# ScalarE's order at one change of layer, and the PSUM bank of the last half block, in an attention and two-MLP kernel

## The diff under test

In `from_two_to_one`, on ScalarE, `snap_u2(n)` moves ahead of `round_in(w)` (the high part of four quarters of the next block's weights) and `sig11(k + 1)` (a sigmoid). In the very last output block, the second half goes into `x_bank` of the group before, and TensorE no longer waits for VectorE ahead of it. VectorE reads the half from there.

```diff
                 for half in range(2):
                     cols = slice(half * DM // 2, (half + 1) * DM // 2)
-                    pe.wait_ge(y_added, n + half - 1)
-                    passes(o_ps[:, (n + half) % 2, cols],
+                    if half == 0:
+                        pe.wait_ge(y_added, n - 1)
+                    passes(o_ps[:, n % 2, cols] if half == 0 else x_bank[LAST[k - 1] % 2][:, 0:DM // 2],
                            [((gh[:, t, f, toks], gl[:, t, f, toks]), (vh[:, f, cols], vl[:, f, cols])) for f in range(FG)]
                            ).then_inc(y_ready, 1)
...
                 snap_p1(n)
                 sig12(k)
                 hi12(k)
+                snap_u2(n)
                 round_in(w)
                 sig11(k + 1)
-                snap_u2(n)
                 round_in_sums(w)
                 snap_u3(n)
...
                     dve.wait_ge(y_added, n - OB2 + 1)
-                    vec.tensor_tensor(part, o_ps[:, (n + half) % 2, half * DM // 2:(half + 1) * DM // 2], part, ALU.add
+                    value = o_ps[:, n % 2, 0:DM // 2] if half == 0 else x_bank[LAST[k - 1] % 2][:, 0:DM // 2]
+                    vec.tensor_tensor(part, value, part, ALU.add
                                       ).then_inc(y_added, 1)
```

## What the kernel has to compute

```python
gate = 1.0 / (1.0 + np.exp(-(x @ w_gate)))
val = x @ w_val
x = gate * val @ w_out                      # first MLP, d_ff 1536
h = x @ w_in
g = h * (1.0 / (1.0 + np.exp(-1.702 * h)))
return g @ w_out2                           # second MLP, d_ff 2048
```

## Where the time went without the edit

| what | value |
|---|---|
| time, median of 3 runs (lowest to highest) | 898.77 us (898.66 to 900.21) |
| the profiled execution: its time / its span | 898.44 us / 896.7 us |
| PE busy (TensorE matmul) | 887.9 us, 99% |
| POOL busy (GpSimd) | 694.3 us, 77% |
| DVE busy (VectorE) | 522.9 us, 58% |
| ACT busy (ScalarE) | 480.6 us, 54% |
| granted TensorE clock | full in all 40 slices |
| PE in the chain that ended last | 98% |

### Its profile

How to read it: one execution, slowest core, us unless ns; L and a number is a source line. 1 busy time by engine, 2 the same in 40 slices (tenths; PEclk the granted TensorE clock), 3 DMA queues, 4 the chain that set the end, 5 groups by cost and what they waited for, 6 DMA issues and landing times.

```text
span 896.7 us, 17622 instructions
## 1 busy us (share of the span) xinstructions
PE 887.9 (99%) x6572; PEld 831.3 (93%) x6572; DVE 522.9 (58%) x961; ACT 480.6 (54%) x964; POOL 694.3 (77%) x551
## 2 busy tenths in 40 slices
PE   8999999999999999999999999999999999999998
PEld 6878899999999999999898899999998999989897
DVE  5767545455555455566666445455656666666666
ACT  5777754554445455445555455544545554545542
POOL 5679989998779999758787869998758887566551
PEclk9999999999999999999999999999999999999999
DMA  8877112222221222222221122422221212132111
GB/s 323 259 231 216 54 61 71 71 70 73 71 62 59 70 72 71 71 71 71 71 72 53 66 72 71 141 72 71 71 71 53 89 48 94 48 117 96 48 48 71
DMA packets 26724, 80.39 MB, mean 90 GB/s; under 512 B 2960, under 2 KB 3216, under 8 KB 26640
## 3 DMA queue, kind: packets, MB, share of 16 engines
q1 hardware_dynamic: 26640, 79.28, 27.5%
HBM read 74.55 MB, written 4.72 MB: 88 GB/s over the span
## 4 chain that ended last, share of the span: by engine, by line
PE 98%; ACT 1%; DMA 1%; issue 0%; DVE 0%; SPq 0%; ACTq 0%; DVEq 0%
PE o_ps L412 39%; PE d_ps L422 7%; PE d_ps L425 7%; PE d_ps L424 7%; PE s_ps L422 6%; PE s_ps L425 6%; PE s_ps L424 6%; PE t_ps L422 3%; PE t_ps L424 3%; PE t_ps L425 3%; PE o_ps L385 2%; PE o_ps L405 1%; PE t_ps L358 1%; PE d_ps L337 1%; PE t_ps L397 1%; PE d_ps L345 1%
## 5 line engine op out<-in xcount | busy, mean ns | idle before, releaser
L1227 DVE TENSOR_TENSOR att<-o_ps,att 128x512 f32<-128x512 f32 (+1 forms) x245 | 152.4, 625 | 112.7 <-PE o_ps L412 110.2
L1473 POOL TENSOR_TENSOR w_lo<-w_sum,w_hi 128x1024 fp32r<-128x1024 f32 x60 | 144.1, 2402 | 69.8 <-ACT w_hi L750 69.8
L1468 POOL TENSOR_TENSOR w_lo<-w_raw,w_hi 128x768 fp32r<-128x768 f32 x60 | 110.9, 1848 | 42.2 <-ACT w_hi L746 42.2
L422 PE MATMUL d_ps<-xs_hi,w_hi 128*128 128x384 f32 x360 | 120.5, 335 | 0.0
L425 PE MATMUL d_ps<-xs_hi,w_lo 128*128 128x384 f32 x360 | 120.4, 335 | 0.0
L424 PE MATMUL d_ps<-xs_lo,w_hi 128*128 128x384 f32 x360 | 120.3, 334 | 0.0
L1486 POOL TENSOR_TENSOR v_lo<-v_raw,v_hi 128x1024 fp32r<-128x1024 f32 x42 | 100.8, 2400 | 20.9 <-ACT v_hi L754 20.9
L412 PE MATMUL o_ps<-v_hi,g_lo 128*128 128x512 f32 x290 | 112.9, 389 | 0.0
L412 PE MATMUL o_ps<-v_lo,g_hi 128*128 128x512 f32 x290 | 112.8, 389 | 0.0
L412 PE MATMUL o_ps<-v_hi,g_hi 128*128 128x512 f32 x290 | 112.6, 388 | 0.1
L1447 POOL TENSOR_TENSOR w_sum<-w_raw 128x256 f32<-128x256 f32 x120 | 88.4, 737 | 23.4 <-PE t_ps L425 20.2
(11 more groups left out here) (122 smaller groups left out, 2048.5 us busy)
## 6 DMA issues: line engine op xcount, KB each, us to landing
v_raw<-in_w_out_dram SPq DMA_DIRECT2D x42, 512.0 KB, 3.5
w_raw<-in_w_gate_val_dram SPq DMA_DIRECT2D x36, 512.0 KB, 3.6
w_raw<-in_w_in_dram SPq DMA_DIRECT2D x24, 512.0 KB, 3.5
vw<-in_v_win_dram SPq DMA_DIRECT2D x16, 390.0 KB, 4.4
vt<-in_v_tok_dram SPq DMA_DIRECT2D x16, 320.0 KB, 4.1
qk<-in_q_t_dram SPq DMA_DIRECT2D x16, 288.0 KB, 3.5
qk<-in_k_t_dram SPq DMA_DIRECT2D x16, 288.0 KB, 4.6
out_dram<-att SPq DMA_DIRECT2D x17, 256.0 KB, 4.4
```

The source lines that it names most:

```text
L422: pe.matmul(bank, wh[:, w, cols], xh[:, x, c, :], start=(start and c == 0), stop=False, skip_group_check=True)
L1227: vec.tensor_tensor(part, value, part, ALU.add).then_inc(y_added, 1)
L1468: gp.tensor_tensor(w_lo[b % 2][:, A11:A22 + 1, :], w_raw[b % 2][:, R11:R22 + 1, :], w_hi[b % 2][:, A11:A22 + 1, :], ALU.subtract).then_inc ...
L1473: gp.tensor_tensor(w_lo[b % 2][:, S1:S4 + 1, :], w_sum[b % 2][:, S1:S4 + 1, :], w_hi[b % 2][:, S1:S4 + 1, :], ALU.subtract).then_inc(ws_re ...
```

## Timing with the edit

New time over old: 0.9981, so close to no change.

The kernel after takes 897.32 us (median of 22 runs, 896.41 to 898.82), beside 899.17 us for the kernel before in the same comparison. The ratio is 0.9981, with a 95% interval of 0.9975 to 0.9988, which is 1.1 to 2.2 us less. One of the 22 runs of the kernel before took 1570.24 us and is not in the ratio; the other 21 lie between 897.52 and 900.21 us. The profiled execution took 897.07 us, its span is 895.4 us, and the span of before is 896.7 us.

What follows compares the result with a forecast made beforehand. TensorE, busy 99% of the span, was taken to bound the kernel. Gains of 1.23 us at the transition and 0.23 us in the last block sum to 1.46 us, so 898.77 becomes 897.3 us, range 896.5 to 898.4.

Steps and rivals of the forecast that it cites:

- The idle time at the transition, 1.23 us: TensorE's wait ahead of p7: with the copy placed first, p7 starts at 502.23 in place of 503.46, 1.23 us earlier.
- The delay of the weights, about 0.38 us, without a new wait: On ScalarE at the transition: weights about 0.38 us later, read three output blocks and two products later, no new wait.
- The last half block, 0.23 us: Last block, 0.28 us of idle: second half starts at 892.91 in place of 893.14, last addition and store 0.23 us earlier.
- both gaps together: TensorE's idle at the transition and in the last block: 1.23 + 0.23 = 1.46 us, 0.16%, and no more.
- The way to end slower: First group's second block: late GpSimd low parts stall TensorE over 1.46 us, about 899.5 us; 0.04 for over 0.2% slower.

## Review

### Why the prediction was right, and which term was small

The prediction was 897.3 us with a gain of 1.46 us. Measured were 897.32 us and a gain of 1.85 us, with an interval of 1.1 to 2.2; the trace shows 1.68.

**The main cause.** TensorE bounds the kernel and no longer stands still at the one transition from the second MLP to the first. There it makes the products p6, p5 and p7 in this order; p6 and p7 add to one running sum, and ScalarE must copy it out between them. In the kernel before, TensorE idled for 1.23 us ahead of p7, because ScalarE had a copy of weights and a sigmoid in its list ahead of that copy. With ScalarE's order changed alone, the kernel took 897.97 us beside 898.94, and the stretch from p5's first matmul to the first output block fell from 3.41 to 2.08 us, exactly as with the full change. With the copy put between the two, that stretch was 2.54 us, and with the copy one step later than before it was 4.77 us. When ScalarE comes to the copy sets when TensorE goes on.

**The idle time at the transition, 1.23 us.** Right. The copy was forecast to run as soon as p6 had ended, and p7 to follow p5 in the stream. The copy starts 0.04 us after p6's end, and p7 starts 0.17 us after p5's last matmul. ScalarE's copy had been ready in the kernel before, too, and stood behind other work. The Trainium skill, page "TensorE: Matmul & The Clock Gate", section "Architectural detail: the array is 16× 32×32, not 1× 128×128", says that ScalarE takes its instructions strictly in order. The trace agrees: p6 had ended at 501.35 in the kernel before, and the copy started only at 502.84, behind the sigmoid. For 0.36 us of that time ScalarE itself stood idle, since the sigmoid's input was not there before VectorE had made it, and the copy that was ready could not pass it.

**The delay of the weights, about 0.38 us, without a new wait.** Right in effect, short in size, and wrong on the place. Measured from p6's last matmul, the weights start 0.74 us after it in place of 0.24, so 0.50 us later: ScalarE now waits 0.13 us longer, for the end of p6, and then comes the copy, which holds the weights back by 0.37 us (502.06 - 501.69). The wait was not in the forecast. The forecast put the block that reads them three output blocks and two products later, but by the program six output blocks and two products lie between. GpSimd's low part of them ends at 504.83 in the kernel after (502.98 + 1.85), and the first product of that block starts at 513.92, with 9.1 us to spare. The 387.60 us from the first output block to the last one stayed at 387.58.

**The last half block, 0.23 us.** It was forecast that TensorE starts the second half earlier by the time for which it had waited for VectorE. Right for the idle time. The second half starts 0.72 us after the first (891.87 - 891.15) in place of 0.94 (893.14 - 892.20), so 0.22 us earlier. With this part alone the stretch from the last block to the last addition fell from 1.96 to 1.62 us, while the timed runs (898.95 beside 898.94 us) can't tell it from nothing. The stores gave nothing: from the last addition to the end of the span it is 2.57 us with the half block alone and 2.54 in the kernel before.

**The term that was left out.** The sum took an idle stretch at its length, and the forecast said that both gaps together hold no more than 1.46 us. But the matmuls right behind a gap start further apart, as the kernel before shows: p7 takes 1.14 us from its first matmul to the first output block, and 1.04 us without the gap, of which 0.08 us is the first matmul alone (the next starts 0.25 us after it, in place of 0.17). In the last half block the six matmuls start over 0.70 us behind the wait and over 0.60 without it. With the copy put between the weights and the sigmoid the idle time was only 0.38 us, and p7 still took 1.12 us, 0.08 more than without a gap, so this cost hardly shrank with the length. Why the matmuls start so was not tried. Two stretches at 0.10 us make 0.20 us, and 1.46 + 0.20 = 1.66 us, beside the 1.68 us of the traces. That the forecast time fell within 0.02 us of the measured one is luck: the time of before that it was taken from (898.77) is 0.40 us under the 899.17 of the larger comparison, and the forecast gain was 0.39 us under the measured one.

**The way to end slower** was that GpSimd gets the weights later and TensorE then waits at the second block. It did not come true: the low part was ready 9.1 us ahead of that block, and the kernel after has no such wait.

### What to carry to other kernels

Where one engine is busy 99% of the time, list the few places at which it waits and ask what the releasing engine was doing when its input was ready. If it was at work that has microseconds to spare, the order in its list can be changed at no cost, and the gain is the idle time plus a little for the restart (0.10 us here). An engine that works through its list in order can also stand idle behind an instruction whose input is late, while a later one is ready: 0.36 us of the wait here was of this kind. A change of 0.2% is best judged by the stretch between two landmarks around it, since a part that isn't touched can vary by more than the gain. And don't take the price of a longer wait from a shorter one: 0.95 us more of idle time cost 2.47 us here.

### What the runs showed of the hardware

A wait of TensorE can cost more than its length. After 1.23 us of idle time the granted clock stayed at 1.00 (2.4 GHz), and the restart cost 0.10 us. With the copy one step later than before, after 2.18 us of idle time, it fell to 0.50 (1.2 GHz), 0.60 us after TensorE was at work again, and stayed there for 3.10 us of unbroken matmuls. That cost 1.52 us (0.42 in p7 and 1.10 in the three output blocks), on top of the idle time and of the restart that the shorter wait has, too. The Trainium skill, page "TensorE: Matmul & The Clock Gate", section "What's actually happening", describes these two levels and a clock that is set by how busy the array has recently been; the trace agrees on the levels, with 0.50 and 1.00. This is the trace of one run of that kernel. Three of its other four runs have the same mean clock (0.998), and one has 1.000 at 901.29 us, beside a median of 901.97. Nor does the length of the idle time alone decide. At the end of the span, the clock fell to 0.50 about 1.6 us after the end of the last matmul with ScalarE's order changed alone (893.64 to 895.3) and 1.7 us after it with the copy between the weights and the sigmoid (895.00 to 896.7), and there it costs nothing. In the kernels before and after it stayed at 1.00 for 2.5 us and more in that place. What decides it was not tried.

The other thing was the noise: over six profiled executions, the first 100 us (most of the attention) took between 100.59 and 103.15 us, while the next 400 us agreed within 0.12 us (400.54 to 400.66).
